# Attention inside a fused kernel: another order of the steps on three engines, one for even and one for odd steps

## The chip, the cores and the metric

One Trainium2 chip, one of its cores. The metric is the device time of one execution in microseconds (us). TensorE is PE in the rows, its weight loads PEld, VectorE DVE, ScalarE ACT, GpSimd POOL and SyncE SP.

## The reference

```python
scores = scale * np.matmul(q, k.transpose(0, 1, 3, 2))      # B, H, S, D = 4, 8, 576, 64
bias = -(cum[:, :, :, None] - cum[:, :, None, :])           # cum = cumsum(max(s, 0))
scores = np.where(causal, -1e9, scores + np.minimum(bias, 0.0))
attn = np.exp(scores - np.max(scores, axis=-1, keepdims=True))
attn = attn / (np.sum(attn, axis=-1, keepdims=True) + 1e-09)
x = np.matmul(attn, v)                                      # heads side by side: 2304 x 512
x = moe(x)                                                  # 8 experts, top 2, relu(x w1) w2
out = (sigmoid(x w_gate) * (x w_val)) w_out
```

All of it is in float32. The change touches only the attention, the first three lines and the last product with v.

## The kernel before

The program is written engine by engine: each engine has a queue that it works off in the order of the code, and semaphores tie the queues together. It has three stages: the attention of 32 heads, the routing and the experts, and a gated layer. The attention ends, and with it the rows that it hands to the routing, at about 265 us.

The attention is a software pipeline of 37 steps, `one_step(g_, u)` with t = 4 g_ + u. Steps 6 to 29 stand in a loop of four steps, the others are written out. An even and an odd step make a pair, since two heads are loaded, turned and weighed together. In step t an engine works on up to four things (`stages`):

- **turn the heads** (`turn_heads`): five transposes put q (even step) or k (odd step) of the heads t and t+1 into PSUM's `PA`. ScalarE's `high(0)`, `high(1)` copy one head each out of it, VectorE's `low(0)`, `low(1)` take the rest that the rounding left, for one head each.
- **score** head t-2: `score_tile(0)` to `(4)`, called s0 to s4 below, are 5 tiles of up to 128 queries with 128 to 576 keys, in the two banks of `PB`. VectorE's `least(j)` adds the mask and finds the row's least value, ScalarE's `exp(j)` makes the probabilities `prob`.
- **turn the probabilities** of head t-3: `turn_probs(0)` to `(4)`, below t0 to t4, are 1, 2, 3, 4 and 5 transposes into the two banks of `PC`. ScalarE's `copy(0..2)` and VectorE's `copy(3)`, `copy(4)` bring them into `probT`.
- **weigh** a pair of heads with v: `weigh(..., j)`, below w0 to w4, into `PD`, half of a pair in the odd step, the rest in the even one; ScalarE's `copy_out` ends the pair. In the rows a weigh matmul counts twice.

The waits that the prediction needs: s2 waits for `least(0)` of its head, s3 for `least(1)`, s4 for `least(3)`, since s4 fills both banks of `PB`, and the next head's s0 for `least(4)`. There are two `scores` buffers, so `least(2)` waits for `exp(0)`, `least(3)` for `exp(1)` and `least(4)` for `exp(2)`. t2, t3 and t4 wait for `copy(0)`, `copy(1)` and `copy(2)`; t0 and t1 for `copy(3)` and `copy(4)` of the head before. `turn_heads` of an odd step waits for `low(1)` of the even one. The line that holds two of these:

```python
at_least(pe, masked, QT * hs_ + (0, 0, 1, 2, 4)[j])     # score_tile(j), masked counts least
at_least(dve, exped, QT * hs_ + j - 1)                  # least(j), exped counts exp
```

`x_rows(b)`, four times in the last steps, turns the finished rows of one batch for the routing.

Of the kernel before, what the change touches and what calls it, by code (L numbers as in the profile page):

```python
# [71 lines left out]
BIG = 1e30  # L72
SCALE = -1.0 / 8.0

FIRST_TILE, LAST_TILE = 1, 2
EVAC_ACT = (0, 1, 2)
EVAC_DVE = (3, 4)

# [1 line left out]
def at_least(engine, semaphore, value):  # L80

    if isinstance(value, int) and value <= 0:
        return
    engine.wait_ge(semaphore, value)
# [31 lines left out]
def program(nc, q, k, v, s, w_gate, w_noise, noise, w1, w2, f_gate, f_val, f_out, out):  # L116
    ctx = ExitStack()
    with ctx:
# [339 lines left out]
        def turned_in(g, u):  # L458

            return PC if is_first_pair(g, u) and u % 2 == 1 else PA  # L460
# [299 lines left out]
        def _(act):  # L760
# [4 lines left out]
            def one_step(g_, u):  # L765
                hq, hs_, hp, pair = stages(g_, u)

                def exp(j):

                    if hs_ is None:  # L770
                        return
                    n, i = (u - 2 + j) % 4, (u - 2) % 2
                    act.wait_ge(masked, QT * hs_ + j + 1)

                    at_least(act, turned, QT * hs_ + (j + 1 - 2 * QT))
                    rows = ROWS[j]
                    nc.scalar.activation(prob[i][j][0:rows, 0:KEYS[j]], scores[n % 2][0:rows, 0:KEYS[j]], ACT.Exp,  # L777
                                         bias=nmax[0:rows, n:n + 1], scale=-1.0,
                                         accum_out=rs[0:rows, hs_, j:j + 1]).then_inc(exped, 1)

                def copy(j):
                    if hp is not None:
                        copy_turned(act, g_, hp, u, j, copied_act,
                                    lambda o_, i_: nc.scalar.activation(o_, i_, ACT.Copy))

                def high(x):

                    if hq is None:
                        return
                    i = u - u % 2 + x  # L790
                    src = turned_in(g_, u)[64 * x:64 * x + 64, 0:S]
                    if u % 2 == 0:
                        act.wait_ge(q_turned, 2 * g_ + u // 2 + 1)
                        if is_first_pair(g_, u):
                            nc.scalar.activation(Q2[i][0:64, 0:S], src, ACT.Copy, scale=SCALE).then_inc(q2_done, 1)
                        nc.scalar.activation(Q1[i][0:64, 0:S], src, ACT.Copy, scale=SCALE).then_inc(qh_done, 1)
                    else:
                        act.wait_ge(k_turned, 2 * g_ + u // 2 + 1)
                        if is_first_pair(g_, u):
                            nc.scalar.activation(K1[i][64:P, :], src, ACT.Copy).then_inc(k1_done, 1)  # L800
                        nc.scalar.activation(K1[i][0:64, :], src, ACT.Copy).then_inc(kh_done, 1)

                def copy_out():
                    if pair is None or u % 2 == 1:
                        return

                    act.wait_ge(weighted, pair + 2)
                    nc.scalar.activation(xT[:, pair, :] if isinstance(pair, int) else
                                         xT[:, bass.ds(pair, 1), :].rearrange("p a n -> p (a n)"),
                                         PD[:, 0:S], ACT.Copy).then_inc(out_copied, 1)  # L810

                exp(0)
                high(0)
                exp(1)
                copy(0)
                copy(1)
                exp(2)
                high(1)
                copy(2)
                exp(3)  # L820
                exp(4)
                copy_out()

            def x_rows(b):

# [112 lines left out]
        def _(dve):  # L938
# [17 lines left out]
            def one_step(g_, u):  # L956
                hq, hs_, hp, pair = stages(g_, u)

                def low(x):

                    if hq is None:
                        return
                    i = u - u % 2 + x
                    src = turned_in(g_, u)[64 * x:64 * x + 64, 0:S]
                    if u % 2 == 0:
                        dve.wait_ge(qh_done, hq + x + 1)
                        nc.vector.scalar_tensor_tensor(out=Q1[i][64:P, 0:S], in0=src, scalar=SCALE,
                                                       in1=Q1[i][0:64, 0:S].bitcast(F32), op0=ALU.mult,
                                                       op1=ALU.subtract).then_inc(ql_done, 1)
                    else:  # L970
                        dve.wait_ge(kh_done, hq + x)
                        nc.vector.tensor_tensor(K2[i][0:64, :], src, K1[i][0:64, :].bitcast(F32), ALU.subtract
                                                ).then_inc(kl_done, 1)

                def copy(j):
                    if hp is not None:
                        copy_turned(dve, g_, hp, u, j, copied_dve, lambda o_, i_: nc.vector.tensor_copy(o_, i_))

                def least(j):

                    if hs_ is None:
                        return
                    n = (u - 2 + j) % 4
                    dve.wait_ge(scored, QT * hs_ + j + 1)

                    at_least(dve, exped, QT * hs_ + j - 1)
                    dve.sem_inc(dve_passed, 1)
                    rows, keys = ROWS[j], KEYS[j]
                    off = 4 * P - P * j
                    if j < QT - 1:  # L990
                        src = PB[:, 512 * (j % 2):512 * (j % 2) + keys]
                        dst = scores[n % 2][:, 0:keys]
                        msk = mask[:, off:off + keys]
                    else:
                        src = PB[0:rows, :].rearrange("p (a n) -> p a n", a=2)[:, :, 0:HALF]
                        dst = scores[n % 2][0:rows, :].rearrange("p (a n) -> p a n", a=2)
                        msk = mask[0:rows, 0:S].rearrange("p (a n) -> p a n", a=2)
                    nc.vector.tensor_tensor_reduce(out=dst, in0=src, in1=msk, scale=1.0, scalar=3e38, op0=ALU.add,  # L998
                                                   op1=ALU.min, accum_out=nmax[0:rows, n:n + 1]).then_inc(masked, 1)

                least(0)
                least(1)
                least(2)
                low(0)
                least(3)
                copy(3)
                least(4)
                low(1)
                copy(4)

            done = [0]

# [137 lines left out]
            for e in range(1, E):  # L1150
                slot = e % 2
                for n in range(W_CHUNKS):
                    cols = slice(W_CHUNK * n, W_CHUNK * (n + 1))
                    source, high, low = raw[slot][:, cols], WX[:, slot, 0, cols], WX[:, slot, 1, cols]
# [77 lines left out]
        def _(pe):  # L1232
# [20 lines left out]
            def one_step(g_, u):  # L1253
                hq, hs_, hp, pair = stages(g_, u)
# [50 lines left out]
                                            prob[i][j][0:rows, P * t:P * t + P], ident[0:rows, 0:rows])  # L1305
                    last.then_inc(turned, 1)

                def weigh_tiles(odd, even):

                    if pair is not None:  # L1310
                        for j in odd if u % 2 else even:
                            weigh(g_, u, pair, j)

                score_tile(0)
                score_tile(1)
                turn_heads()
                turn_probs(0)
                score_tile(2)
                turn_probs(1)
                weigh_tiles(odd=(1,), even=(4,))  # L1320
                score_tile(3)
                turn_probs(2)
                turn_probs(3)
                weigh_tiles(odd=(), even=(0,))
                score_tile(4)
                turn_probs(4)
                weigh_tiles(odd=(3,), even=(2,))

            def score(i, j):

# [9 lines left out]
            def weigh(g_, u, pair, j):  # L1340

                pp = (u - 5) // 2 % 2 if u % 2 else (u - 6) // 2 % 2
                rows = ROWS[j]
                if j == FIRST_TILE:
                    pe.wait_ge(v_loaded[pp], 16 * 3 * g_)

                    at_least(pe, out_copied, pair + 1)

                pe.wait_ge(*copies_before(2 * pair + 1, j))
                for t in range(j + 1):  # L1350
                    for hh in range(2):
                        c0 = TURNED_AT[j] + rows * t
                        last = pe.matmul(PD[64 * hh:64 * hh + 64, P * j:P * j + rows], vin[pp][:, t, hh, :],  # L1353
                                         probT[2 * pp + hh][:, c0:c0 + rows],
                                         start=(t == 0), stop=(t == j), skip_group_check=True)
                if j == LAST_TILE:
                    last.then_inc(weighted, 1)
# [217 lines left out]
```

## Time and profile before

| what | value |
|---|---|
| median of 3 runs | 1315.4 us (1314.61 to 1317.57) |
| profiled execution | 1316.61 us, its span 1314.8 us |
| busy share of the span | PE 95%, PEld 82%, DVE 40%, ACT 38%, POOL 28% |
| mean busy time in 100 to 120 us | PE 19.66, PEld 15.51, DVE 15.77, ACT 16.88 of 20 us |
| TensorE clock granted | 0.81 in 0 to 20 us, 0.76 in 20 to 40 us, 1.00 from 40 to 260 us |
| s0 of step 6 starts | 43.62 us |
| s0 of step 32 starts | 215.97 us |

The profiled execution took 1.8 us more than its span and 1.2 us more than the median. A busy share is that of the records; a TensorE record lasts until its last value has landed, so two matmuls overlap in the records, and a TensorE that is 98% busy by them can still have room. How far apart two matmuls start says more than how long they last.

### The profile page before, as it was taken

The numbers are of one execution on the slowest core, as the hardware profiler recorded it, in microseconds if no ns is written. First come the engines' busy times: TensorE is split into PE (matmuls) and PEld (weight loads), VectorE is DVE, ScalarE is ACT, GpSimd is POOL, SyncE is SP. The second block draws the span as 40 slices with busy tenths as digits, with TensorE's granted clock in tenths as the row PEclk, the third lists the DMA queues.
The fourth block names the chain that finished last, engine by engine and source line by source line (L and its number), as shares of the span: only waits on it lengthen the run. The fifth ranks groups of instructions, "written<-read, shape, count | busy, mean of one in ns | idle before, by whom it ended". The sixth has DMA issues, their size and how long they took to land.

```text
span 1314.8 us, 23335 instructions
## 1 busy us (share of the span) xinstructions
PE 1251.3 (95%) x7406; PEld 1084.3 (82%) x7407; DVE 521.8 (40%) x896; ACT 494.9 (38%) x1052; POOL 372.8 (28%) x405
## 2 busy tenths in 40 slices
PE   6999999926999999999999999999999999999998
PEld 5777777826888888888888888789999999999997
DVE  6788777696006060523324143333122222312211
ACT  5788887312343343343343333421212121121211
POOL 3222221263335354545445455401010010100000
PEclk7999999967999999999999999999999999999999
DMA  4232324351124366242415141211010020100000
GB/s 101 54 76 58 79 55 156 134 195 27 34 78 144 100 203 228 82 141 76 160 48 175 41 135 48 89 32 49 25 49 25 1 63 10 48 24 0 24 1 24
DMA packets 100344, 101.50 MB, mean 77 GB/s; under 512 B 70128, under 2 KB 70128, under 8 KB 100272
## 3 DMA queue, kind: packets, MB, share of 16 engines
q1 hardware_dynamic: 84144, 64.12, 16.4%
q0 software_dynamic: 7344, 20.87, 5.7%
q10 hardware_dynamic: 8816, 15.99, 3.3%
q8 instruction: 24, 0.39, 0.1%
q14 instruction: 16, 0.13, 0.0%
HBM read 80.06 MB, written 22.73 MB: 78 GB/s over the span
## 4 chain that ended last, share of the span: by engine, by line
PE 88%; DVE 6%; issue 3%; ACT 2%; DMA 1%; ACTq 0%; DVEq 0%; POOL 0%; POOLq 0%
PE PB L1412 10%; PE PB L1411 10%; PE PB L1410 10%; PE PD L1410 9%; PE PD L1412 9%; PE PD L1411 8%; PE PA L1412 4%; PE PA L1410 4%; PE PA L1411 4%; PE PD L1353 3%; PE PB L1334 3%; PE PC L1445 3%; PE PC L1304 2%; PE PB L1336 2%; PE PA L1418 1%
## 5 line engine op out<-in xcount | busy, mean ns | idle before, releaser
L1157 DVE CAST WX<-raw 128x1024 fp32r<-128x1024 f32 x56 | 56.0, 999 | 284.5 <-DMA raw<-in_moe_w 284.5
L1200 DVE TENSOR_TENSOR gv<-sig,PB 128x384 f32<-128x384 f32 x72 | 39.9, 554 | 298.8 <-PE PB L1412 298.7
L713 POOL TENSOR_TENSOR hsTl<-hsT,hsTh 128x512 fp32r<-128x512 f32 x84 | 123.5, 1491 | 108.5 <-ACT hsT L876 108.4
L1410 PE MATMUL PB<-WX,xsTh 128*128 x344 | 138.2, 402 | 1.5 <-POOL xsTl L704 1.5
L1412 PE MATMUL PB<-WX,xsTl 128*128 x344 | 135.3, 393 | 0.0
L1410 PE MATMUL PD<-WX,hsTh 128*128 x336 | 135.2, 402 | 0.0
L1411 PE MATMUL PB<-WX,xsTh 128*128 x344 | 135.0, 393 | 0.0
L1412 PE MATMUL PD<-WX,hsTl 128*128 x336 | 131.6, 392 | 0.0
L1411 PE MATMUL PD<-WX,hsTh 128*128 x336 | 130.9, 390 | 0.0
L777 ACT ACTIVATE prob<-scores,nmax 128x128 f32<-128x128 f32 (+4 forms) x160 | 96.0, 600 | 39.3 <-DVE nmax L998 37.3
L914 ACT ACTIVATE sig<-PA 128x384 f32<-128x384 f32 x72 | 35.4, 492 | 186.3 <-PE PA L1412 186.3
L998 DVE CUSTOM_DVE_ANT_0 scores<-PB,mask 128x128 f32<-128x128 f32 (+4 forms) x160 | 85.6, 541 | 48.3 <-PE PB L1336 34.1
L704 POOL TENSOR_TENSOR xsTl<-xsT,xsTh 128x512 fp32r<-128x512 f32 x43 | 62.4, 1452 | 141.3 <-ACT xsT L859 141.3
L919 ACT ACTIVATE gvh<-gv 128x384 fp32r<-128x384 f32 x72 | 37.8, 525 | 160.5 <-DVE gv L1200 160.5
L863 ACT ACTIVATE hs<-PB 128x1024 f32<-128x1024 f32 x43 | 44.1, 1026 | 138.6 <-PE PB L1412 138.6
L1412 PE MATMUL PA<-x2h,WGl 128*128 128x384 f32 x284 | 95.7, 337 | 0.0
L1410 PE MATMUL PA<-x2h,WGh 128*128 128x384 f32 x284 | 95.6, 336 | 0.0
L1411 PE MATMUL PA<-x2l,WGh 128*128 128x384 f32 x284 | 95.3, 336 | 0.0
L1412 PE MATMUL PB<-x2h,WVl 128*128 128x384 f32 x284 | 94.9, 334 | 0.0
L1410 PE MATMUL PB<-x2h,WVh 128*128 128x384 f32 x284 | 94.9, 334 | 0.0
L1411 PE MATMUL PB<-x2l,WVh 128*128 128x384 f32 x284 | 94.9, 334 | 0.0
L882 ACT ACTIVATE ys<-PD 128x512 f32<-128x512 f32 x43 | 25.7, 598 | 172.7 <-PE PD L1412 172.7
(249 smaller groups left out, 2738.5 us busy)
## 6 DMA issues: line engine op xcount, KB each, us to landing
raw<-in_moe_w SPq DMA_DIRECT2D x32, 1024.0 KB, 5.2
y_d<-ys ACTq DMA_DIRECT2D x43, 256.0 KB, 2.9
out<-fin SPq DMA_DIRECT2D x18, 256.0 KB, 2.1
qin<-in_q SPq DMA_DIRECT2D x32, 128.0 KB, 2.4
kin<-in_k SPq DMA_DIRECT2D x32, 128.0 KB, 2.4
vin<-in_v SPq DMA_DIRECT2D x32, 128.0 KB, 2.3
x_d<-xtok ACTq DMA_DIRECT2D x16, 256.0 KB, 2.0
raw_g<-in_moe_w_gate SPq DMA_DIRECT2D x4, 768.0 KB, 4.7
```

What stands on the lines that cost most here:

```text
L704: nc.gpsimd.tensor_tensor(xsTl[:, :], xsT[:, :], xsTh[:, :].bitcast(F32), ALU.subtract).then_inc(xsl_done, 1)
L713: nc.gpsimd.tensor_tensor(hsTl[:, cols], hsT[:, cols], hsTh[:, cols].bitcast(F32), ALU.subtract).then_inc(hTl_done, 1)
L777: nc.scalar.activation(prob[i][j][0:rows, 0:KEYS[j]], scores[n % 2][0:rows, 0:KEYS[j]], ACT.Exp, bias=nmax[0:rows, n:n + 1], scale=-1.0, a ...
L863: nc.scalar.activation(hs[:, :], PB[:, :], ACT.Relu).then_inc(h_copied, 1)
L998: nc.vector.tensor_tensor_reduce(out=dst, in0=src, in1=msk, scale=1.0, scalar=3e38, op0=ALU.add, op1=ALU.min, accum_out=nmax[0:rows, n:n + ...
L1157: nc.vector.tensor_copy(high, source).then_inc(w_high, 1)
L1200: nc.vector.tensor_tensor(gv[:, :], sig[:, :], PB[:, 512 * (f % 2):512 * (f % 2) + GN], ALU.mult).then_inc(gv_done, 1)
L1334: pe.matmul(PB[:, bank:bank + w], Q1[i][:, P * j:P * j + P], K1[i][:, k0:k0 + w], start=True, stop=False)
L1353: last = pe.matmul(PD[64 * hh:64 * hh + 64, P * j:P * j + rows], vin[pp][:, t, hh, :], probT[2 * pp + hh][:, c0:c0 + rows], start=(t == 0) ...
L1410: pe.matmul(acc, hi, w_hi, start=first, stop=False)
L1411: pe.matmul(acc, hi, w_lo, start=False, stop=False)
L1412: return pe.matmul(acc, lo, w_hi, start=False, stop=final)
```

## The change

Nothing is added or left out: each engine issues as many instructions as before. Written out by step, TensorE had s0 s1, heads, t0, s2, t1, weigh, s3, t2 t3, weigh, s4, t4, weigh in every step; now it has one order for even steps and one for odd. A pair is weighed in three runs (odd w3, then w0 w4; even w1 w2), not in five (odd w1, w3; even w4, w0, w2). So w3 is now the first tile, which waits for v and for the pair before to be copied out. `exp`, `high` and the copies on ScalarE, and `least`, `low` and the copies on VectorE, have two orders as well.

```diff
-FIRST_TILE, LAST_TILE = 1, 2
+FIRST_TILE, LAST_TILE = 3, 2
...
 # ScalarE
-                exp(0)
-                high(0)
-                exp(1)
-                copy(0)
-                copy(1)
-                exp(2)
-                high(1)
-                copy(2)
-                exp(3)
-                exp(4)
-                copy_out()
+                if u % 2 == 0:
+                    exp(0)
+                    copy(0)
+                    copy(1)
+                    exp(1)
+                    high(0)
+                    exp(2)
+                    high(1)
+                    copy(2)
+                    exp(3)
+                    exp(4)
+                    copy_out()
+                else:
+                    exp(0)
+                    copy(0)
+                    high(0)
+                    copy(1)
+                    exp(1)
+                    high(1)
+                    exp(2)
+                    copy(2)
+                    exp(3)
+                    exp(4)
...
 # VectorE
-                least(0)
-                least(1)
-                least(2)
-                low(0)
-                least(3)
-                copy(3)
-                least(4)
-                low(1)
-                copy(4)
+                if u % 2 == 0:
+                    least(0)
+                    least(1)
+                    least(2)
+                    least(3)
+                    low(0)
+                    least(4)
+                    low(1)
+                    copy(3)
+                    copy(4)
+                else:
+                    least(0)
+                    least(1)
+                    least(2)
+                    low(0)
+                    least(3)
+                    low(1)
+                    copy(3)
+                    least(4)
+                    copy(4)
...
 # TensorE
-                score_tile(0)
-                score_tile(1)
-                turn_heads()
-                turn_probs(0)
-                score_tile(2)
-                turn_probs(1)
-                weigh_tiles(odd=(1,), even=(4,))
-                score_tile(3)
-                turn_probs(2)
-                turn_probs(3)
-                weigh_tiles(odd=(), even=(0,))
-                score_tile(4)
-                turn_probs(4)
-                weigh_tiles(odd=(3,), even=(2,))
+                if u % 2 == 0:
+                    score_tile(0)
+                    score_tile(1)
+                    turn_probs(0)
+                    turn_probs(1)
+                    score_tile(2)
+                    score_tile(3)
+                    turn_heads()
+                    turn_probs(2)
+                    turn_probs(3)
+                    score_tile(4)
+                    weigh_tile(1)
+                    weigh_tile(2)
+                    turn_probs(4)
+                else:
+                    score_tile(0)
+                    score_tile(1)
+                    turn_heads()
+                    turn_probs(0)
+                    turn_probs(1)
+                    score_tile(2)
+                    score_tile(3)
+                    weigh_tile(3)
+                    turn_probs(2)
+                    turn_probs(3)
+                    score_tile(4)
+                    weigh_tile(0)
+                    weigh_tile(4)
+                    turn_probs(4)
```

TensorE, the start of the even step 30, the first one behind the loop (`PB` takes scores, two rows a block of keys; `PA` takes the heads, `PC` the probabilities; 128x128 is t0, x2 is t1). Before:

```order
L1334 MATMUL PB<-K_0_77,Q_0_69 128x256
L1336 MATMUL PB<-K_0_81,Q_0_73 128x256
L1334 MATMUL PB<-K_0_77,Q_0_69 128x256
L1336 MATMUL PB<-K_0_81,Q_0_73 128x256
L1249 MATMUL PA<-ident,qin_64 128x128 x5
L1304 MATMUL PC<-ident,prob_0_90 128x128
L1334 MATMUL PB<-K_0_77,Q_0_69 128x384
L1336 MATMUL PB<-K_0_81,Q_0_73 128x384
L1304 MATMUL PC<-ident,prob_1_91 128x128 x2
```

and now:

```order
L1371 MATMUL PB<-K_0_77,Q_0_69 128x256
L1373 MATMUL PB<-K_0_81,Q_0_73 128x256
L1371 MATMUL PB<-K_0_77,Q_0_69 128x256
L1373 MATMUL PB<-K_0_81,Q_0_73 128x256
L1327 MATMUL PC<-ident,prob_0_90 128x128
L1327 MATMUL PC<-ident,prob_1_91 128x128 x2
L1371 MATMUL PB<-K_0_77,Q_0_69 128x384
L1373 MATMUL PB<-K_0_81,Q_0_73 128x384
L1371 MATMUL PB<-K_0_77,Q_0_69 128x512
L1373 MATMUL PB<-K_0_81,Q_0_73 128x512
```

The heads have left the place between s1 and t0 (they come behind s3), and s2 and s3 are one run.

VectorE, the same step from `least(2)` on (each `least` is an operation and a read of its `nmax`; `Q` from `PA` is `low`, `probT` from `PC` is `copy`). Before:

```order
L998 ISA scores_107,nmax<-PB,mask 128x384
L998 ISA nmax 128x1
L967 SCALAR_TENSOR_TENSOR Q_2_71<-PA,Q_2_71 64x576
L998 ISA scores_108,nmax<-PB,mask 128x512
L998 ISA nmax 128x1
L977 COPY probT_98<-PC 128x512
L998 ISA scores_107,nmax<-PB,mask 64x576
L998 ISA nmax 64x1
L967 SCALAR_TENSOR_TENSOR Q_3_72<-PA,Q_3_72 64x576
L977 COPY probT_98<-PC 128x320
```

and now:

```order
L1010 ISA scores_107,nmax<-PB,mask 128x384
L1010 ISA nmax 128x1
L1010 ISA scores_108,nmax<-PB,mask 128x512
L1010 ISA nmax 128x1
L979 SCALAR_TENSOR_TENSOR Q_2_71<-PA,Q_2_71 64x576
L1010 ISA scores_107,nmax<-PB,mask 64x576
L1010 ISA nmax 64x1
L979 SCALAR_TENSOR_TENSOR Q_3_72<-PA,Q_3_72 64x576
L989 COPY probT_98<-PC 128x512
L989 COPY probT_98<-PC 128x320
```

`copy(3)` has moved behind `least(4)` and `low(1)`, so between `least(4)` and the next head's `least(0)` stand three operations, not two.

ScalarE, the start of the odd step 31 (`prob` is `exp`, `K` is `high`, `probT` is `copy`). Before:

```order
L777 ACTIVATE prob_0_90,rs<-scores_108,nmax 128x128
L801 ACTIVATE K_2_79<-PA 64x576
L777 ACTIVATE prob_1_91,rs<-scores_107,nmax 128x256
L784 ACTIVATE probT_95<-PC 128x128
L784 ACTIVATE probT_95<-PC 128x256
L777 ACTIVATE prob_2_92,rs<-scores_108,nmax 128x384
```

and now:

```order
L777 ACTIVATE prob_0_90,rs<-scores_108,nmax 128x128
L784 ACTIVATE probT_95<-PC 128x128
L801 ACTIVATE K_2_79<-PA 64x576
L784 ACTIVATE probT_95<-PC 128x256
L777 ACTIVATE prob_1_91,rs<-scores_107,nmax 128x256
L801 ACTIVATE K_3_80<-PA 64x576
```

`exp(1)`, on which `least(3)` waits, now stands behind both copies and `high(0)`.

## Rows read from the trace of the kernel before

**Rows 1.** Busy time by stretch: us, then PE, PEld, DVE, ACT, POOL, clock, DMA share, GB/s

```profile
43.62:215.97 172.35, 167.99 (x1615) 134.08 (x1613) 137.23 (x365) 143.49 (x404) 47.31 (x77) 1.00 0.32 79
```

**Rows 2.** Waits of 43 to 216 us: total us, times, longest

```profile
PEld PB L1334 <- DVE nmax L998: 10.0, 38, 0.4
```

**Rows 3.** Timeline of TensorE, one even step: start us, duration us

```profile
109.98 0.39 PE L1334 MATMUL PB<-K,Q 128*128 128x256 f32 x1
...
110.56 0.71 PE L1249 MATMUL PA<-ident,qin 128*128 128x128 f32 x5
111.11 0.27 PE L1304 MATMUL PC<-ident,prob 128*128 128x128 f32 x1
...
111.59 0.38 PE L1304 MATMUL PC<-ident,prob 128*128 128x128 f32 x2
111.90 0.80 PE L1353 MATMUL PD<-probT,vin 128*64 128x64 f32 x20
112.63 0.50 PE L1334 MATMUL PB<-K,Q 128*128 128x512 f32 x1
...
113.21 0.93 PE L1304 MATMUL PC<-ident,prob 128*128 128x128 f32 x7
114.07 0.44 PE L1353 MATMUL PD<-probT,vin 128*64 128x128 f32 x4
114.44 0.40 PE L1334 MATMUL PB<-K,Q 128*128 128x288 f32 x1
...
115.17 0.52 PE L1304 MATMUL PC<-ident,prob 64*128 64x64 f32 x5
115.62 0.88 PE L1353 MATMUL PD<-probT,vin 128*64 128x128 f32 x12
116.43 0.39 PE L1334 MATMUL PB<-K,Q 128*128 128x256 f32 x1
```

**Rows 4.** Timeline of VectorE, from an odd step into the next even one

```profile
103.76 0.49 DVE L977 COPY probT<-PC 128x320 f32<-128x320 f32 x1
104.17 0.28 DVE L998 CUSTOM_DVE_ANT_0 scores<-PB,mask 128x128 f32<-128x128 f32 x1
...
106.84 0.69 DVE L998 CUSTOM_DVE_ANT_0 scores<-PB,mask 128x512 f32<-128x512 f32 x1 [0.25 <-PE PB L1336]
...
108.63 0.75 DVE L998 CUSTOM_DVE_ANT_0 scores<-PB,mask 64x576 f32<-64x576 f32 x1 [0.48 <-PE PB L1336]
...
109.42 0.76 DVE L972 TENSOR_TENSOR K<-PA,K 64x576 fp32r<-64x576 f32 x1
...
110.21 0.49 DVE L977 COPY probT<-PC 128x320 f32<-128x320 f32 x1
...
110.77 0.29 DVE L998 CUSTOM_DVE_ANT_0 scores<-PB,mask 128x128 f32<-128x128 f32 x1
...
111.97 0.56 DVE L998 CUSTOM_DVE_ANT_0 scores<-PB,mask 128x384 f32<-128x384 f32 x1 [0.43 <-ACT prob L777]
```

**Rows 5.** Timeline of TensorE: s4 of that odd step

```profile
107.60 0.40 PE L1334 MATMUL PB<-K,Q 128*128 128x288 f32 x1 [0.21 <-DVE nmax L998]
```

**Rows 6.** Timeline of ScalarE, the start of that even step

```profile
111.26 0.40 ACT L777 ACTIVATE prob<-scores,nmax 128x128 f32<-128x128 f32 x1 [0.81 <-DVE nmax L998]
...
111.66 0.63 ACT L796 ACTIVATE Q<-PA 64x576 fp32r<-64x576 f32 x1
...
112.19 0.50 ACT L777 ACTIVATE prob<-scores,nmax 128x256 f32<-128x256 f32 x1
...
112.68 0.52 ACT L784 ACTIVATE probT<-PC 128x128 f32<-128x128 f32 x2
...
113.10 0.61 ACT L777 ACTIVATE prob<-scores,nmax 128x384 f32<-128x384 f32 x1
```

**Rows 7.** Timeline of step 2 and 3: `least(4)`, then s0, nothing else between

```profile
20.45 0.75 DVE L998 CUSTOM_DVE_ANT_0 scores<-PB,mask 64x576 f32<-64x576 f32 x1 [1.60 <-PE PB L1336]
...
21.35 0.55 PE L1334 MATMUL PB<-K,Q 128*128 128x256 f32 x1 [1.12 <-DVE nmax L998]
```

More of the change, by code:

```diff
@@ L803, in copy_out @@
                 def copy_out():
-                    if pair is None or u % 2 == 1:
+                    if pair is None:
                         return
@@ L1306, in turn_probs, with weigh_tile @@
                     last.then_inc(turned, 1)
-                def weigh_tiles(odd, even):
+                def weigh_tile(j):
                     if pair is not None:
-                        for j in odd if u % 2 else even:
-                            weigh(g_, u, pair, j)
-                score_tile(0)
-                score_tile(1)
-                turn_heads()
-                turn_probs(0)
-                score_tile(2)
-                turn_probs(1)
-                weigh_tiles(odd=(1,), even=(4,))
-                score_tile(3)
-                turn_probs(2)
-                turn_probs(3)
-                weigh_tiles(odd=(), even=(0,))
-                score_tile(4)
-                turn_probs(4)
-                weigh_tiles(odd=(3,), even=(2,))
+                        weigh(g_, u, pair, j)
+                if u % 2 == 0:
[27 more added lines that the diff above has]
+                    turn_probs(4)
             def score(i, j):
```

## The prediction

> **What bounds the kernel now.** I read the page first, then the waits of the attention, then the timeline of each engine over one pair of steps. Outside the attention nothing is touched, so the change is worth what it gives per pair of steps, times the pairs, plus the two ends. The row of the steady stretch says how many us that is about: from s0 of step 6 to s0 of step 32 there are 13 pairs in 172.35 us, 13.26 us a pair, at full clock (2.4 GHz) throughout [rows 1]. TensorE is busy for 167.99 us of it, which looks like a bound. It is one only in part: matmul records overlap, and the list of waits has TensorE's weight load for a score tile waiting 38 times, in a stretch of 26 steps, for VectorE's `nmax` [rows 2]. The reader should see two things together: TensorE nearly full, and a ring TensorE, VectorE, ScalarE that is nearly as long as the step. The even step takes 6.45 us [rows 3], so the odd one takes 6.81.
>
> **What TensorE saves.** From start to start in one even step [rows 3]: s0 s1 0.58, heads 0.55, t0 with s2 0.48, t1 0.31, w4 0.73, s3 0.58, t2 t3 0.86, w0 0.37, s4 0.73, t4 0.45, w2 0.81. A weigh run has a fixed part: 4 records take 0.37 and 12 take 0.81, so 0.055 each and 0.15 for the run. A score run behind something else also has one: s3 is two matmuls of 512 columns, 0.34 and 0.24 in the timeline, 0.10 more for the first. Now I lay the new order out of the same pieces. Even: 0.58, t0 t1 0.45, s2 s3 0.90, heads 0.57, t2 t3 0.86, s4 0.73, w1 w2 (20 records) 1.25, t4 0.45: 5.79. Odd: 0.58, heads 0.57, t0 t1 0.45, s2 s3 0.90, w3 (16) 1.03, t2 t3 0.86, s4 0.73, w0 w4 0.95 (0.15, four at 0.055, twenty at (0.73 - 0.15)/20 = 0.029), t4 0.45: 6.52. Together 12.31, 0.95 below the 13.26 of now. That is what is to be had if nobody has to be waited for.
>
> **What the ring takes.** I go round the ring of one pair, with the durations of the rows, in the new order. Times are from s0 of the even step.
> - s0 to `least(0)` 0.79 (109.98 to 110.77) [rows 3, 4]; from there to `exp(0)` 0.49 [rows 4, 6]: 1.28.
> - `exp(0)` 0.40 (111.26 to 111.66), then both copies 0.42 (112.68 to 113.10) [rows 6]: `exp(1)` at 2.10.
> - `exp(1)` to `least(3)`: `exp(0)` to the waiting `least(2)` took 0.71 (111.26 to 111.97) [rows 4, 6], and `exp(1)` lasts 0.09 longer (0.49 against 0.40): 0.80, so 2.90. VectorE now has no `low(0)` ahead of it.
> - `least(3)` to s4 0.76, s4 to `least(4)` 1.03 [rows 4, 5]: 4.69. `low(0)` fits in ahead: the heads end at about 2.9, `high(0)` behind them, and `low(0)` 0.78 later at 3.7, done by 4.5. This cover is thin, 0.2.
> - `least(4)` to `low(1)` 0.79, `low(1)` to the next 0.79 [rows 4]: `copy(3)` at 6.27.
> - `copy(3)` then `copy(4)` then `least(0)` of the odd step. A copy of 0.49 is followed by `least(0)` after 0.41 (103.76 to 104.17) [rows 4], so 0.08 overlap. `copy(3)` has the length of a `least(3)`, 0.69; the pair of copies isn't in the trace, and is bounded by 0.61 and 0.69. I take 0.61, the nearest row being a copy too: `least(0)` at 7.29. TensorE is at its s0 by about 6.1 and does not set this.
> - `exp(0)` 7.78. Then copy, `high(0)`, copy: 0.40 + 0.42 + 0.53 (111.66 to 112.19) [rows 6], `exp(1)` at 9.13. `high(0)` ahead of a copy isn't in the trace; without an overlap it is 0.63, so 0.53 to 0.63 and I take the first.
> - `least(3)` 9.93. `low(0)` has just ended before it (`high(0)` at about 8.3, `low(0)` 9.1 to 9.9). s4 0.76 later at 10.69.
> - VectorE's order now holds up `least(4)`: `least(3)` 0.73, `low(1)` 0.79, `copy(3)` 0.61: `least(4)` at 12.06, where s4 alone would allow 11.72. To the next s0 it takes 0.90 [rows 7]: 12.96.
>
> So the ring is 12.96 against 13.26, 0.30 less, and 3.9 us over 13 pairs. TensorE's gain of 0.95 doesn't come through: `exp(1)` stands further back, and VectorE has `low(1)`, `copy(3)` and `copy(4)` in a row. With the copies unlapped (three times 0.08) and `high(0)` at 0.63 it is 13.30 and the gain is gone. TensorE in the odd step stands just inside this: t1 waits for `copy(4)` (6.88 + 0.49 and 0.15), starts at about 7.5, and has from there 0.31 + 0.90 + 1.03 + 0.86 + 0.73 + 0.95 + 0.45 = 5.23, so 12.75, 0.2 before its s0.
>
> What moves at no cost: `copy(2)` ends 5.3 and 11.6 into the pair, ahead of t4 at 5.6 and 12.3; today the odd step's t4 stands waiting for it. `weighted` comes no later for VectorE's and ScalarE's copies and for SyncE's loads of v, as w2 ends before t4 now. GpSimd's copies of Q and K follow `high` by some 0.7 us and are wanted a step later.
>
> The Trainium skill, on the page VectorE: DVE Perf Modes, section The DRAIN you can't avoid, says that the next VectorE operation doesn't issue until the pipeline of the one before is empty. Row and rule differ here: `least(0)` started 0.41 us into a copy of 0.49 [rows 4], and the measurement decides. By the rule the three places would each take 0.08 more, the ring would be 13.20 and the time about 3 us above my forecast.
>
> **The ends.** In step 2 the five transposes of the heads leave the place ahead of s2 and s3; at half clock they are about twice 0.55 [rows 3], and the ring of that step is shorter by near 1 us. In step 3 the longer way to `exp(1)` gives some 0.7 us back. Steps 32 and 33 turn no heads, so `high` and `low` are gone from the ring: a gain up to 0.8. Step 34 ends in t4 with nothing behind it, where w2 (0.81) [rows 3] used to hide `copy(4)`, and `x_rows(1)` waits for that: a loss of up to 0.8. I count -0.5 together, within 1.5 either way.
>
> **The sum.** -3.9 - 0.5 = -4.4 against the profiled execution of 1316.6, 1312.2; that one lay 1.2 above the median, so 1311.0. What can be told from no change here is 0.2%, 2.6 us, which is 0.20 us a pair.
>
> **The rivals.**
> - *TensorE is the bound and the gaps close.* Speaks for it: TensorE was busy for 97% of the stretch [rows 1]. Against it: its load waits for `nmax` are from the ring, which the change lengthens in two places. Time: 13 x 0.95 = 12.3 and 0.5 less, 1302.6.
> - *No change.* The ring closes at 13.2 to 13.4, by the unlapped copies, a slower `high(0)`, or the thin cover of `low(0)` in the even step. For it: three of my terms aren't in the trace, and all three err to one side. Time: 1313 to 1317.
> - *Slower.* The place is TensorE's odd step. t1 now waits for `copy(4)`, which stands behind `low(1)` and `copy(3)` of the even step, and behind t1 wait 5.23 us of TensorE work, ending with t4, whose copy opens the next pair. Each run that begins at a semaphore may cost a further gap; the fixed part of 0.15 holds one. If those 5.23 us become 6.2, the pair is 13.7: 13 x 0.45 - 0.5 = 5.4 more, 1320.8. It decides from 6.0 us on. For it: today's odd step already takes 0.36 more than the even one. Against it: the work is the same pieces in fewer runs.
> - *The reverse of the saving by runs:* that the 0.15 belongs to the tile, not to the run. Then TensorE has 0.3 less to gain, 12.6, still under the ring, so nothing moves.
>
> **How the numbers follow.** The forecast, a ring of 12.8 to 13.15: 0.47, time 1311.0, its own range 1308 to 1314. TensorE as the bound, or a ring well under 12.8: 0.14. No change: 0.22. Slower: 0.17. The forecast's case and TensorE's make faster 0.61, of which 0.02 fall within 0.2%; so faster 0.59, same 0.24, slower 0.17. The range reaches down to 1302, TensorE's case, and up to 1318, where the slower case begins; about 0.08 lie below and 0.12 above.
>
> **What would show it.** In the profile after: a pair of 12.96 us between two even s0; TensorE's records waiting for `nmax` at s4 of both steps and at t1 of the odd step for `copy(4)`; `least(3)` started by ScalarE's `exp(1)` in both steps, 2.9 after s0 in the even one; `low(1)`, `copy(3)`, `copy(4)`, `least(0)` without a gap, 2.60 us long. Wrong if `copy(3)` to `copy(4)` takes 0.69 or more, if `exp(1)` of the odd step isn't 1.35 behind `exp(0)`, or if TensorE goes from t1 to s0 without a wait and is still the last.

## The result, and the profile after

The changed kernel takes 1309.4 us, median of 20 runs (1306.16 to 1318.69), against 1316.4 us for the kernel before, median of 20 runs (1313.95 to 1318.31). The ratio is 0.9957, with a 95% interval of 0.9948 to 0.9967: some 7 us faster by the medians. The forecast was 1311.0.

The page of the profiled execution after (1308.17 us): its span, the busy time, and each engine's share of the chain that ended last, which is the work followed back from the last instruction to whatever released it:

```profile
span 1306.5 us, 23335 instructions
PE 1245.6 (95%) x7406; PEld 1082.7 (83%) x7407; DVE 517.9 (40%) x896; ACT 494.1 (38%) x1052; POOL 368.8 (28%) x405
...
PE 91%; DVE 5%; issue 1%; DMA 1%; ACT 1%; ACTq 0%; POOL 0%; DVEq 0%; POOLq 0%
```

The same chain in the kernel before:

```profile
PE 88%; DVE 6%; issue 3%; ACT 2%; DMA 1%; ACTq 0%; DVEq 0%; POOL 0%; POOLq 0%
```

The busy shares don't move: a pair that is 4% shorter in an eighth of the span can't be seen in them. The chain does move, from 88 to 91% TensorE. In the steady stretch alone (43 us to s0 of step 32) it lies on TensorE for 93% of the time, and for 67% before. That looks as if TensorE were the bound now; the runs below with less work on TensorE test it. How much was gained, and where, is told by the stretches between starts of s0. The kernel after, busy time by stretch (us, then PE, PEld, DVE, ACT, POOL, clock, DMA share, GB/s); the rows are step 2, steps 3, 4, 5, steps 6 to 31, steps 32 and 33, the tail from `x_rows(0)` of step 34 on, then the routing up to the first expert matmul:

```profile
13.88:20.53 6.65, 5.35 (x17) 4.08 (x18) 3.62 (x12) 3.44 (x9) 1.42 (x3) 0.50 0.33 38
20.53:28.39 7.86, 5.98 (x32) 5.33 (x33) 5.47 (x15) 5.62 (x18) 2.17 (x4) 0.79 0.56 118
28.39:34.12 5.73, 4.72 (x32) 3.74 (x32) 4.00 (x13) 5.09 (x15) 1.79 (x3) 1.00 0.47 107
34.12:40.94 6.82, 6.72 (x74) 5.45 (x73) 6.08 (x16) 5.34 (x18) 1.85 (x3) 1.00 0.39 88
40.94:207.06 166.12, 165.02 (x1614) 133.40 (x1613) 136.40 (x365) 143.75 (x404) 47.51 (x77) 1.00 0.34 84
207.06:218.91 11.85, 11.41 (x115) 9.11 (x116) 7.67 (x24) 9.01 (x28) 0.00 (x0) 1.00 0.30 94
218.91:256.77 37.86, 32.03 (x337) 28.38 (x335) 24.79 (x42) 11.23 (x15) 9.76 (x20) 0.99 0.36 126
...
256.77:312.86 56.09, 25.15 (x164) 23.59 (x165) 49.43 (x73) 6.52 (x9) 24.52 (x13) 0.67 0.40 119
```

The same stretches of both traces, in us (those of before from its starts of s0 at 13.64, 21.35, 28.65, 35.40, 43.62, 215.97 and of the later marks at 228.78, 265.76 and 319.69):

| stretch | before | after | difference |
|---|---|---|---|
| up to s0 of step 2 | 13.64 | 13.88 | +0.24 |
| step 2 | 7.71 | 6.65 | -1.06 |
| step 3 | 7.30 | 7.86 | +0.56 |
| step 4 | 6.75 | 5.73 | -1.02 |
| step 5 | 8.22 | 6.82 | -1.40 |
| steps 6 to 31 | 172.35 | 166.12 | -6.23 |
| steps 32, 33 | 12.81 | 11.85 | -0.96 |
| tail, from `x_rows(0)` on | 36.98 | 37.86 | +0.88 |
| routing, to the first expert matmul | 53.93 | 56.09 | +2.16 |
| the rest of the span | 995.11 | 993.64 | -1.5 |

So the pair of steps went from 13.26 to 166.12 / 13 = 12.78 us in the mean, which gives 6.2 of the 8.3 us by which the spans differ. The start gives 2.7, the end of the attention nothing (-0.96 + 0.88), and two stretches of untouched code take 2.2 and give 1.5. In the first of these two, the routing, TensorE waits 6.25 us for the first gather, where it waited 5.26, and the 44 `ident` transposes around it are busy for 8.6 us, not 7.5. After it the clock in the experts' first 11 us was 1.00, and 0.85 before.

The waits of the kernel after, 43 to 215 us (total us, times, longest):

```profile
DVE scores L1010 <- ACT prob L777: 11.9, 24, 1.1
PEld PB L1371 <- DVE nmax L1010: 11.8, 50, 0.7
ACT prob L777 <- DVE nmax L1010: 9.3, 27, 0.9
```

TensorE's load still waits for `nmax`, 11.8 us in 50 waits where it was 10.0 in 38 [rows 2]: the gaps didn't close, a shorter ring and a shorter row of work on TensorE moved together. One pair after, an even step and the odd one behind it, the starts that make the ring (start us, duration us; waits in square brackets):

```profile
104.95 0.38 PE L1371 MATMUL PB<-K,Q 128*128 128x256 f32 x1
...
105.74 0.29 DVE L1010 CUSTOM_DVE_ANT_0 scores<-PB,mask 128x128 f32<-128x128 f32 x1 [0.23 <-PE PB L1373]
...
106.23 0.40 ACT L777 ACTIVATE prob<-scores,nmax 128x128 f32<-128x128 f32 x1 [0.27 <-DVE nmax L1010]
...
107.05 0.51 ACT L777 ACTIVATE prob<-scores,nmax 128x256 f32<-128x256 f32 x1
...
107.81 0.69 DVE L1010 CUSTOM_DVE_ANT_0 scores<-PB,mask 128x512 f32<-128x512 f32 x1 [0.31 <-issue]
...
108.57 0.40 PE L1371 MATMUL PB<-K,Q 128*128 128x288 f32 x1
...
109.58 0.75 DVE L1010 CUSTOM_DVE_ANT_0 scores<-PB,mask 64x576 f32<-64x576 f32 x1 [0.20 <-PE PB L1373]
...
110.37 0.76 DVE L979 SCALAR_TENSOR_TENSOR Q<-PA,Q 64x576 fp32r<-64x576 f32 x1
...
110.99 0.39 PE L1371 MATMUL PB<-K,Q 128*128 128x256 f32 x1
...
111.17 1.09 DVE L989 COPY probT<-PC 128x512 f32<-128x512 f32 x2
...
112.17 0.28 DVE L1010 CUSTOM_DVE_ANT_0 scores<-PB,mask 128x128 f32<-128x128 f32 x1
...
112.66 0.40 ACT L777 ACTIVATE prob<-scores,nmax 128x128 f32<-128x128 f32 x1 [0.28 <-DVE nmax L1010]
...
113.22 0.63 ACT L801 ACTIVATE K<-PA 64x576 fp32r<-64x576 f32 x1
...
113.75 0.37 ACT L784 ACTIVATE probT<-PC 128x256 f32<-128x256 f32 x1
...
114.02 0.50 ACT L777 ACTIVATE prob<-scores,nmax 128x256 f32<-128x256 f32 x1
...
114.78 0.69 DVE L1010 CUSTOM_DVE_ANT_0 scores<-PB,mask 128x512 f32<-128x512 f32 x1
...
115.53 0.40 PE L1371 MATMUL PB<-K,Q 128*128 128x288 f32 x1
...
116.91 0.74 DVE L1010 CUSTOM_DVE_ANT_0 scores<-PB,mask 64x576 f32<-64x576 f32 x1
...
117.77 0.38 PE L1371 MATMUL PB<-K,Q 128*128 128x256 f32 x1
```

The even step takes 6.04, the odd one 6.78. What to see: `least(4)` (109.58) to `least(0)` of the odd step (112.17) is 2.59 us of VectorE without a gap, and the odd step's s0 (110.99) starts 1.18 before the `least(0)` that reads it, where the even one's (104.95) needs 0.79. In the middle of the pair TensorE is ahead, and VectorE sets the end. The last gap of VectorE before that stretch is the 0.20 us ahead of `least(4)`.

The pairs come in two lengths by turns, 12.76 to 12.79 and 12.82 to 12.86, and the last one, into step 32, takes 12.47. The pair shown is of the longer kind. The kinds differ at their end: from `least(4)` of the odd step to the next s0 it is 0.86 us here, and 0.80 in the pair before.

### The profile page after: what moved, and what is told of

Same layout as the page of the kernel before. It is cut to its first block, busy times and chain, and to the rows that moved or that the text cites. A ratio compares the mean times of both kernels' runs of the same rounds, so it can differ in the third digit from the quotient of the medians.

```text
span 1306.5 us, 23335 instructions
## 1 busy us (share of the span) xinstructions
PE 1245.6 (95%) x7406; PEld 1082.7 (83%) x7407; DVE 517.9 (40%) x896; ACT 494.1 (38%) x1052; POOL 368.8 (28%) x405
## 4 chain that ended last, share of the span: by engine, by line
PE 91%; DVE 5%; issue 1%; DMA 1%; ACT 1%; ACTq 0%; POOL 0%; DVEq 0%; POOLq 0%
PE PB L1449 10%; PE PB L1448 10%; PE PB L1447 10%; PE PD L1447 9%; PE PD L1449 9%; PE PD L1448 9%; PE PD L1390 4%; PE PA L1449 4%; PE PA L1447 4%; PE PA L1448 4%; PE PC L1327 4%; PE PB L1371 3%; PE PC L1482 3%; PE PB L1373 2%; PE PA L1455 1%
```

## The experiments

All comparisons are with the kernel before, run on the same chip.

**TensorE's order alone, then the other two alone.** Is the gain TensorE's, or is it made only with the other orders?

```diff
 # e1_tensore_only, against the kernel before: TensorE's order as in the changed kernel
-FIRST_TILE, LAST_TILE = 1, 2
+FIRST_TILE, LAST_TILE = 3, 2
...
 # e2_act_dve_only, against the changed kernel: TensorE's order as before
-FIRST_TILE, LAST_TILE = 3, 2
+FIRST_TILE, LAST_TILE = 1, 2
...
```

> TensorE's new order and the weighing in three runs, with ScalarE's and VectorE's order of before. The ring theory: the time stays within 2 us of before (ratio 0.998 to 1.002), since in the even step high(0) and low(0) now wait for heads that come behind s3 while exp(1) and least(3) stand behind them; least(3) would start 4.4 after s0, not 2.9, the even step takes about 7.2, the odd one about 6.1, the pair 13.3. The rival, that the fewer runs on TensorE are what was gained: 0.995 or lower, a pair of 12.8.

Measured: ratio 1.0108 (1.009 to 1.0127), 1329.8 us, so neither the 0.998 to 1.002 of the ring theory nor the rival's 0.995. The pairs take 13.81 to 14.26, 13.93 in the mean of 13, and 0.67 more than before in each is 8.7 of the 13.6 us lost. The kernel with TensorE's order alone, from an even s0 to the next:

```profile
114.88 0.39 PE L1348 MATMUL PB<-K,Q 128*128 128x256 f32 x1
...
116.25 0.40 ACT L777 ACTIVATE prob<-scores,nmax 128x128 f32<-128x128 f32 x1 [0.65 <-DVE nmax L998]
...
117.83 0.65 ACT L796 ACTIVATE Q<-PA 64x576 fp32r<-64x576 f32 x1 [1.09 <-PE PA L1249]
118.38 0.50 ACT L777 ACTIVATE prob<-scores,nmax 128x256 f32<-128x256 f32 x1
...
119.29 0.69 DVE L998 CUSTOM_DVE_ANT_0 scores<-PB,mask 128x512 f32<-128x512 f32 x1
...
120.05 0.40 PE L1348 MATMUL PB<-K,Q 128*128 128x288 f32 x1
...
122.48 0.39 PE L1348 MATMUL PB<-K,Q 128*128 128x256 f32 x1
```

ScalarE still has `high(0)` between `exp(0)` and `exp(1)`, and the heads are now turned behind s3: it stands 1.09 us for them, `exp(1)` starts at 3.50 and `least(3)` at 4.41 after s0, as expected. I had the even step at 7.2 and it takes 7.60: behind s4 stand 20 records of w1 w2 and t4, and I had counted only VectorE's gate for the next s0. So s4 late is s0 late, at full length. The odd step takes 6.25 to 6.66 us, where I had 6.1. ScalarE's even order in the changed kernel, with both copies and `exp(1)` ahead of `high(0)`, is what avoids this.

> ScalarE's and VectorE's new orders with TensorE's order of before. The ring theory: slower than before, a pair of 13.5 to 13.8 and a ratio of 1.003 to 1.006, since least(0) of the odd step comes 1.6 after s0 (copy(3) and copy(4) ahead of it) and s3 is no earlier. The rival, that the orders of ScalarE and VectorE carry the gain by themselves: 0.997 or lower.

Measured: ratio 1.0057 (1.0043 to 1.0071), 1324.4 us; the pair 13.88 (98.25 to 112.13), even 6.59, odd 7.29. The ratio is as expected, the pair 0.08 above its range. In the rows below VectorE's two copies hold the odd step's `least(0)` back to 1.48 us after its s0 (104.84), and TensorE waits for it, with t1 and a weigh run still ahead of s3:

```profile
105.31 1.09 DVE L989 COPY probT<-PC 128x512 f32<-128x512 f32 x2
...
106.32 0.28 DVE L1010 CUSTOM_DVE_ANT_0 scores<-PB,mask 128x128 f32<-128x128 f32 x1
...
106.66 0.19 PEld L1357 LDWEIGHTS PB<-K,Q 128*128 128x128 f32 x1 [0.47 <-DVE nmax L1010]
```

Each half of the change makes the kernel slower, 1.1% and 0.6%; together they make it 0.4% faster. No run has ScalarE's order without VectorE's, so what each of these two gives isn't known.

**Is TensorE the bound of what is left?** Eight of w4's ten matmuls are left out, in the odd step, so the last 64 queries of each head get another result.

```diff
-                for t in range(j + 1):
+                for t in range(j + 1 if j < 4 else 1):
...
-                                         start=(t == 0), stop=(t == j), skip_group_check=True)
+                                         start=(t == 0), stop=(t == (j if j < 4 else 0)), skip_group_check=True)
```

> The changed kernel with 8 of the 10 matmuls of w4 left out (the last 64 queries of a head see only the first 128 keys, so the attention's result for them is another). TensorE has 0.46 less to do in each odd step, in the run ahead of t4 and the next s0. If the ring sets the pair, it stays at 12.82 within 0.05 between two even s0. If TensorE sets the odd step, it falls to 12.4 or lower.

Measured, in a single run: 1306.4 us, and what counts is the pair. From 103.11 to 115.87 it is 12.76, and the eleven pairs up to s0 of step 28 take 12.76 to 12.78: the longer kind is gone there. The mean of 13 is 12.75, against 12.78. TensorE's run of w0 w4 lasts 0.55 instead of 1.02, and the load of the next s0, which stood 0.16 for `nmax`, stands 0.57: the wait takes up what the work gave. The kernel without eight matmuls of w4, s0 of two even steps:

```profile
103.11 0.39 PE L1371 MATMUL PB<-K,Q 128*128 128x256 f32 x1 [0.43 <-DVE nmax L1010]
...
115.87 0.19 PEld L1371 LDWEIGHTS PB<-K,Q 128*128 128x128 f32 x1 [0.57 <-DVE nmax L1010]
```

0.46 us less on TensorE in each odd step shortens the pair by 0.03: TensorE's odd step isn't what sets it. The chain that ended last now lies on TensorE for 42% of the steady stretch, where it was 93%. So TensorE and the ring are that near to each other in the changed kernel: 0.03 us a pair decides which of them the chain names, and its share says little about what a change there is worth. (The time itself is 3 us under the changed kernel's median; it is a single run, and its granted clock was 1.00 from 20 to 43 us, in steps 3 to 5.)

**The ring's two loose ends.** `copy(3)` of the even step goes ahead of `least(4)`, into the gap of 0.20 us there, and w0 goes to the even step, so that TensorE's odd step is shorter. First both, then each alone, with the changed kernel once more beside them.

```diff
 # e6_copy3_only, and e4_copy3_w0_moved
                     low(0)
+                    copy(3)
                     least(4)
                     low(1)
-                    copy(3)
                     copy(4)
 # e7_w0_only, and e4_copy3_w0_moved
                     score_tile(4)
+                    weigh_tile(0)
                     weigh_tile(1)
...
                     score_tile(4)
-                    weigh_tile(0)
                     weigh_tile(4)
```

> The changed kernel with two moves in the even step: VectorE's copy(3) ahead of least(4), where it waits for nobody, and w0 weighed in the even step ahead of w1, not in the odd one. Ring theory: least(0) of the odd step starts 0.15 earlier, TensorE has 0.2 less in the odd step, the pair is 12.65 and the time 1.5 to 2.5 us below the changed kernel (ratio to before 0.993 to 0.995). Rival, that TensorE's sum over both steps counts: no change against the changed kernel.

> The changed kernel as it is, on the same chip as the three next, to compare them with. The ratio to before should be 0.995 to 0.996 again, and the pair 12.78 to 12.82.

> The changed kernel with only VectorE's copy(3) moved ahead of least(4) in the even step; w0 stays in the odd step. The ring theory with TensorE close behind: least(0) of the odd step comes 0.15 earlier, but TensorE's heads wait for low(1) and its odd step has no room, so the pair falls by 0.05 or less, under 1 us. Rival, that VectorE's chain alone sets the pair: it falls by 0.15, 2 us.

> The changed kernel with only w0 moved from the odd step into the even one. VectorE's chain from least(4) of the even step to least(0) of the odd one is as before, TensorE has 0.2 less behind it. Ring theory: the pair stays within 0.05 of 12.80, the time within 1 us of the changed kernel. Rival, that the odd step is set by TensorE: 0.2 less a pair, 2.6 us.

| kernel | ratio to before | 95% | median us | pair us, mean of 13 (even + odd) |
|---|---|---|---|---|
| changed kernel, again | 0.9950 | 0.9938 to 0.9963 | 1309.5 | 12.77 (6.05 + 6.7 to 6.8) |
| w0 alone | 0.9944 | 0.9929 to 0.9959 | 1309.7 | 12.75 (6.27 + 6.50) |
| `copy(3)` alone | 0.9933 | 0.9920 to 0.9946 | 1307.5 | 12.58 (6.05 + 6.5 to 6.6) |
| both | 0.9930 | 0.9916 to 0.9944 | 1307.3 | 12.61 (6.26 + 6.34) |

The kernel with both was run on another chip than the other three; each ratio is to the kernel before on the same chip.

w0 moves 0.2 us from the odd step into the even one and the pair stays, as expected; so the even step too has 0.2 us to spare on TensorE. `copy(3)` takes 0.20 us off the pair by itself. I had expected 0.05 at most, on the idea that TensorE stands close behind the ring and would take over; the rival, that VectorE's chain alone sets the pair, was right, and its -0.15 a little small. For both together I had 12.65 and a ratio of 0.993 to 0.995, and the ratio came at its lower edge. The kernel with `copy(3)` moved, VectorE around the odd step's s0:

```profile
108.92 0.69 DVE L989 COPY probT<-PC 128x512 f32<-128x512 f32 x1
...
109.53 0.74 DVE L1010 CUSTOM_DVE_ANT_0 scores<-PB,mask 64x576 f32<-64x576 f32 x1
...
110.30 0.76 DVE L979 SCALAR_TENSOR_TENSOR Q<-PA,Q 64x576 fp32r<-64x576 f32 x1
...
110.53 0.39 PE L1371 MATMUL PB<-K,Q 128*128 128x256 f32 x1
...
111.10 0.49 DVE L989 COPY probT<-PC 128x320 f32<-128x320 f32 x1
...
111.50 0.28 DVE L1010 CUSTOM_DVE_ANT_0 scores<-PB,mask 128x128 f32<-128x128 f32 x1
```

`least(0)` starts 0.97 after s0 instead of 1.18, from `least(4)` on without a gap as before. What the move gains is the gap it fills: 0.20. Both edits together have the pair of `copy(3)` alone within 0.03, so there is nothing in w0. The version with `copy(3)` moved is faster than the kernel before by 0.54 to 0.80%; against the changed kernel its median is 2.0 us lower, and the intervals (0.9920 to 0.9946, 0.9938 to 0.9963) overlap a little. The 0.20 us of the pair is firmer: in its trace every pair but the one from step 8 (12.73) takes 12.44 to 12.66, where the changed kernel has 12.76 to 12.86 and 12.47 at the end. 13 x 0.20 = 2.6 us.

**The clock in the fill.** Before, step 5 took 8.22 us with the granted clock at 0.57 in 36 to 40 us, 1.40 more than after. Six transposes of `ident` at the end of steps 3 and 4 keep TensorE busy in the kernel before.

```diff
 # e8_before_kept_warm, in the kernel before
                 weigh_tiles(odd=(3,), even=(2,))
+                if isinstance(g_, int) and 4 * g_ + u in (3, 4):
+                    keep_busy(6)
```

> The kernel before with six transposes of the identity added at the end of steps 3 and 4, into a part of PSUM that nobody reads yet, where TensorE waits for least(4) anyway. If the granted clock of 0.57 in 36 to 40 us, in step 5, was what made that step 1.4 us longer than in the changed kernel, it takes 6.9 to 7.2 us now at full clock and the time falls by 1 to 1.5 us. If the order of the work was the cause, step 5 stays at 8.2.

Measured: ratio 1.0006 (0.9994 to 1.0017), no change. Its profile by stretch, up to 36 us and from there to s0 of step 6:

```profile
13.60:36.00 22.40, 18.26 (x104) 15.60 (x105) 14.42 (x40) 15.39 (x41) 5.38 (x9) 0.75 0.43 83
36.00:42.46 6.46, 6.25 (x59) 5.10 (x57) 4.96 (x15) 4.97 (x16) 1.85 (x3) 1.00 0.38 88
```

At full clock step 5 takes 6.4 us instead of 8.22 (I had 6.9 to 7.2), so its length in the trace of before was the clock. Yet the timed runs gained nothing, where I expected -1 to -1.5 us. Two things on record bear on it. Steps 3 and 4, with the transposes in them, take 7.77 and 7.08 us, 0.47 and 0.33 more than before, so of step 5's 1.8 us some 1.2 are left at s0 of step 6 (42.46), and 0.4 in the span. And the profiled execution isn't like most of the timed ones: the granted clock over the whole execution was 0.982 in it and 0.981 to 0.983 in four more (the five have a median of 1314.5 us), and 0.976 to 0.979 in the other seven (1317.4 us). The kernel before had 0.976 to 0.980 on the same chip. How much of the loss is the one and how much the other these runs don't tell.

## Why the prediction was right, and where its sizes were off

The side, the mechanism and the range held: a ring TensorE, VectorE, ScalarE sets the pair, and half of TensorE's saving of 0.95 us comes through (forecast a third). The number looks closer than it was. The forecast counted 4.4 us off, from a median before of 1315.4 over 3 runs; over 20 runs that median is 1316.4, and the change took off 7.0.

**The ring of the new order: right, 0.14 too long in the pair shown.** From s0 at 104.95, forecast and measured: `exp(0)` 1.28 and 1.28, `exp(1)` 2.10 and 2.10, `least(3)` 2.90 and 2.86, s4 3.66 and 3.62, `least(4)` 4.69 and 4.63, `copy(3)` 6.27 and 6.22, `least(0)` of the odd step 7.29 and 7.22, `exp(1)` 9.13 and 9.07, `least(3)` 9.93 and 9.83, s4 10.69 and 10.58, `least(4)` 12.06 and 11.96, s0 12.96 and 12.82. No term is off by more than 0.04, but those that are off nearly all err to one side: `exp(1)` to `least(3)` takes 0.76, where I had 0.80, in both steps, and `least(4)` to s0 0.86, where I had 0.90. In the shorter pairs that last term is 0.80, and the ring was 0.2 too long. The mean over the 13 pairs is 12.78: 0.48 less a pair instead of 0.30, 6.2 us instead of 3.9. TensorE was to be at the odd s0 by about 6.1 and starts it at 6.04. Two of the signs didn't come: s4 of the even step starts 0.76 behind `least(3)` as laid out but its load has no wait, since TensorE's t2 and t3 end at the same moment, and t1 of the odd step has no listed wait for `copy(4)`.

**The three prices that weren't in the trace.** Both copies and the `least(0)` behind them take 1.00 (111.17 to 112.17), forecast 0.61 + 0.41 = 1.02. `high(0)` to the copy behind it takes 0.53 (113.22 to 113.75), so the 1.35 from `exp(0)` to `exp(1)` was 1.36. The cover of `low(0)` held: `least(4)` waits 0.20 for TensorE's s4, not for `low(0)`. The rule of the Trainium skill, VectorE: DVE Perf Modes, section The DRAIN you can't avoid, was read too widely in the prediction: the same section goes on to say that a next operation that is not held starts earlier. The rows here fit that: two copies of 0.69 and 0.49 and the next start are 1.00 apart, not 1.18, so row and page don't differ, and the 13.20 that I had by the rule wasn't the page's.

**TensorE isn't the bound: right,** by the run with eight matmuls of w4 less: the pair stays at 12.76 to 12.78. "TensorE is the bound and the gaps close" would have given 12.31. The slower rival, 6.0 us from t1 on in the odd step, didn't come: TensorE is at the next s0 with 0.16 to spare in the pair shown, the 0.2 that I had laid out, and with nothing to spare in the shorter pairs.

**The ends were mis-sized, by the steps that I left out.** Forecast -0.5; the table has -2.7 for the start of the pipeline, then -0.96 and +0.88. Step 2 (-1.06 at a clock of 0.50 in both, forecast near -1) and step 3 (+0.56, forecast +0.7) came as said, as did steps 32 and 33 (-0.96, up to -0.8) and the loss at `x_rows(1)` (+0.88, up to +0.8). In step 3 some of that is luck: the clock was 0.68 before and 0.79 after, and at 1.00, in the run without eight matmuls of w4, the step takes 6.59 us instead of 7.86. Step 4 (-1.02) and step 5 (-1.40) had no term. Step 4 has no weigh runs, so its length is the ring's alone at full clock, 6.75 before and 5.73 after. Step 5 before ran with the clock at 0.57 in 36 to 40 us, and the run with the warm transposes has it at 6.4 at full clock, no more than the 6.82 after; its -1.40 is the clock's, and by that run the new order costs 0.4 there. After the attention +2.16 and -1.5 come with the same instructions. So of 8.3 us in the two profiles 6.2 are the pairs', and steps 2, 3, 4 and 32 on come to -1.6 (-1.06 + 0.56 - 1.02 - 0.96 + 0.88): 7.8 for the orders, against 7.0 by the medians. With step 5's 0.4 it is 7.4. The rest is not shown to be the change's. The wrong step is "The ends", -0.5 where those steps gave -1.6, with no term for step 4, and next to it the size of the ring, -3.9 where it gave -6.2.

**"No change" didn't come.** It rested on unlapped copies, a slower `high(0)` and the thin cover of `low(0)`; the two prices came out at their lower bounds, and the cover held.

## What to carry to other kernels

Cost a reordering by the ring, not by the engine's saving: go round it once with the start-to-start times of each instruction that waits, in both kernels, and expect the gain to be the smaller of the two differences. When an order moves work on one engine, the engines that serve it must move too; here either half alone cost 0.6 to 1.1%. Then look for the one gap inside the ring's back-to-back stretch on the engine that sets it: the 0.20 us ahead of `least(4)`, filled by one line, gave 0.20 us a pair, as much as can be had there, while work that was taken off TensorE, 99% busy in the records of the stretch and 93% of the chain that ended last, gave 0.03.

## What the runs showed of the hardware

TensorE's granted clock in the fill, the steps up to 43 us, differs between executions of nearly the same order. In 36 to 40 us it was 0.57 in the kernel before and 1.00 in the changed one; in 30 to 33 us 0.56 in the kernel with `copy(3)` moved and 1.00 in the changed kernel again; with w0 moved it was 0.70 in the mean of 26 to 43 us. The two levels are 1.2 and 2.4 GHz. A stretch at the lower one costs a microsecond or two in the pipeline's start: step 5 of the old order 8.22 us at 0.79 in the mean against 6.40 at 1.00 (with the transposes ahead of it), step 4 with w0 moved 7.89 at 0.59 against 5.73 in the changed kernel at 1.00. From 44.70 to 218 us it was 1.00 in all of these profiles, and the length of a pair repeats from run to run: the changed kernel has 12.76 to 12.86 in both its profiles, up to step 30.

The mean clock of a whole execution goes with its time, and it was low only under TensorE's new order. The changed kernel's 20 runs go from 1306.16 us at 0.981 to 1318.69 at 0.968, and the four from 1315.05 us on are all at 0.974 or less. Of 50 runs of kernels with TensorE's new order on record 10 have a clock under 0.976, and of 44 with the old one, where the clock is on record, none. Where in those executions the clock was low, and why, these runs don't show.
